# Two feed-forward networks behind chunked attention: from plain tile products to seven-product block form on pairs of tiles

**Trace summary.** The page is one execution under the profiler, slowest core; times in us unless marked ns, Lnnn a source line. Parts: engine busy times, 40 slices in busy tenths (PEclk is TensorE's granted clock), DMA queues, the critical chain, the costliest instruction groups (busy, mean ns, idle before and its releaser), DMA issues.

```text
span 1862.0 us, 25333 instructions
## 1 busy us (share of the span) xinstructions
PE 1827.6 (98%) x9864; PEld 1468.3 (79%) x9864; DVE 809.6 (43%) x1246; ACT 395.2 (21%) x644; POOL 130.1 (7%) x66
## 2 busy tenths in 40 slices
PE   7899999999999999999999999999999999999999
PEld 5678778878788777878788888878888788878887
DVE  5865646465656556564652222222222222222222
ACT  1222222222222222222221111111121112111111
POOL 5900000000000000001550000000000000000000
PEclk8999999999999999999999999999999999999999
DMA  8322222221213132213220201010100101010000
GB/s 182 113 52 63 37 69 45 63 52 41 58 34 80 35 80 35 64 23 136 90 68 1 68 1 68 1 69 0 37 31 1 69 0 68 0 69 1 23 1 23
DMA packets 208533, 90.86 MB, mean 49 GB/s; under 512 B 192032, under 2 KB 198176, under 8 KB 206368
## 3 DMA queue, kind: packets, MB, share of 16 engines
q1 hardware_dynamic: 204960, 63.99, 14.0%
q10 hardware_dynamic: 1152, 16.78, 2.1%
q0 software_dynamic: 2304, 8.39, 1.4%
HBM read 62.91 MB, written 26.21 MB: 48 GB/s over the span
## 4 chain that ended last, share of the span: by engine, by line
PE 94%; DVE 3%; SPq 1%; issue 1%; DMA 0%; ACT 0%; DVEq 0%
PE acc L336 37%; PE hb L336 36%; PE ab L336 16%; PE ab L374 2%; PE ab L350 2%; DVE tmp L674 1%; DVE hid L677 1%; SPq L203 1%; DVE tmp L652 0%; DMA kn<-in_k 0%; SPq L221 0%; PE acc L361 0%; DVE pt L663 0%; DVE total L648 0%; DVE total L646 0%
## 5 line engine op out<-in xcount | busy, mean ns | idle before, releaser
L336 PE MATMUL hb<-x,w 128*128 128x512 f32 x3024 | 749.6, 396 | 12.9 <-DVE kt L629 6.5
L336 PEld LDWEIGHTS hb<-x,w 128*128 128x128 f32 x3024 | 568.5, 188 | 151.3 <-DVE kt L629 8.6
L336 PE MATMUL acc<-hid,w 128*128 128x512 f32 x1728 | 433.7, 400 | 4.4 <-DVE hid L677 4.4
L336 PEld LDWEIGHTS acc<-hid,w 128*128 128x128 f32 x1728 | 321.9, 189 | 80.4 <-DVE hid L677 3.6
L336 PE MATMUL ab<-x,w 128*128 128x512 f32 x1296 | 319.6, 395 | 0.0
L336 PE MATMUL acc<-w,hid 128*128 128x512 f32 x1296 | 316.3, 395 | 0.0
L336 PEld LDWEIGHTS ab<-x,w 128*128 128x128 f32 x1296 | 243.6, 188 | 58.4
L336 PEld LDWEIGHTS acc<-w,hid 128*128 128x128 f32 x1296 | 243.4, 188 | 58.4
L674 DVE TENSOR_TENSOR tmp<-tmp 128x512 f32<-128x512 f32 x144 | 121.8, 846 | 303.0 <-ACT tmp L555 300.7
L722 DVE TENSOR_TENSOR tmp<-hb,tmp 128x512 f32<-128x512 f32 x108 | 74.7, 691 | 386.3 <-ACT tmp L599 386.3
L555 ACT ACTIVATE tmp<-hb 128x512 f32<-128x512 f32 x144 | 86.1, 598 | 588.5 <-PE hb L336 552.1
(11 more groups left out here) (32 smaller groups left out, 442.7 us busy)
## 6 DMA issues: line engine op xcount, KB each, us to landing
mid<-x ACTq DMA_DIRECT2D x8, 2048.0 KB, 6.4
x<-mid SPq DMA_DIRECT2D x8, 2048.0 KB, 7.8
vn<-in_v SPq DMA_DIRECT2D x72, 128.0 KB
qn<-in_q SPq DMA_DIRECT2D x128, 64.0 KB
kn<-in_k SPq DMA_DIRECT2D x128, 64.0 KB
out<-y_out SPq DMA_DIRECT2D x32, 256.0 KB
w_raw<-in_moe_w_in POOLq DMA_DIRECT2D x8, 512.0 KB, 4.8
w_raw<-in_moe_w_out POOLq DMA_DIRECT2D x8, 512.0 KB, 4.5
```

The lines of the kernel that those rows point to most:

```text
L336: mm = nc.tensor.matmul(dst, stat[a], mov[b], start=first and i == 0, stop=last and i == 2)
```

**Starting point.**

| | before |
|---|---|
| median of 3 runs | 1863.77 us (1862.56 to 1864.71) |
| span of the profiled execution | 1862.0 us |
| TensorE matmul busy (PE) | 1827.6 us, 98% |
| TensorE weight load busy (PEld) | 1468.3 us, 79% |
| VectorE busy (DVE) | 809.6 us, 43% |
| ScalarE busy (ACT) | 395.2 us, 21% |
| GpSimd busy (POOL) | 130.1 us, 7% |
| chain of waits that ended last | PE 94%, DVE 3% |
| DMA | 90.86 MB, mean 49 GB/s |

**Reference program.**

```python
# q, k, v: (8, 8, 576, 64)
scores = q_c @ k_c.T / sqrt(64)              # per chunk of 64 rows
attn = exp(scores - max(scores)); attn = attn / (sum(attn) + 1e-9)
x = (attn @ v_c)                             # as (4608, 512)
h = np.maximum(x @ w_in, 0.0)                # 512 -> 2048
x = h * h @ w_out                            # 2048 -> 512
g = x @ w_gate                               # 512 -> 1536
silu = g * (1.0 / (1.0 + np.exp(-g)))
out = silu * (x @ w_val) @ w_out2            # 1536 -> 512
```

**Change tried.** Every network product is now computed in blocks of 2x2 with seven block products instead of eight (Winograd's variant of Strassen's scheme). The two row blocks are two tiles, so tiles are taken in pairs, and the left-over rows are a pair of 256 columns. A "half" is one network on one pair; there are ten. The features in and out are split in two as well. For each half the kernel

- makes four sums of blocks of x on GpSimd and cuts the seven operands on ScalarE and VectorE,
- runs stages "in" and "out", twice each (half the hidden width at a time); one step of such a stage is six matmuls with one 256 KB piece of prepared weights,
- recombines the seven products: a bank is copied to SBUF by ScalarE and added to another bank by VectorE,
- makes three sums of the four hidden blocks per pair of 128-feature blocks, and cuts the seven operands of "out".

The weights are no longer resident. Their seven combinations are made once (sums on GpSimd, cut on ScalarE and VectorE or GpSimd), stored to DRAM (`wd`), and streamed through a ring of 16 pieces for every half. The first ten lots are made before the first products, the others during the halves of the first three pairs.

Attention runs for the whole first pair (eight units) before the networks; the other 28 units are woven in, the first 16 of them two per turn. The output of the second network comes out transposed, so TensorE turns it back (144 transposes of 128x128). The order of the halves is the first network on pairs 0 to 2, then alternately the second and the first. All loops are unrolled.

```diff
-    ROW = [(kind, f + lag) for f in range(F1) for kind, lag in (("H", LAG), ("O", 0))]
+    HALVES = [(0, 0), (1, 0), (2, 0), (0, 1), (3, 0), (1, 1), (4, 0), (2, 1), (3, 1), (4, 1)]
+    WIDTH = [COLS // 2 if p == LEFT else COLS for p, _ in HALVES]
+    QUADS = (w_in.shape[1] // (2 * P), w_gate.shape[1] // (2 * P))
+    NK = (QUADS[0] // 2, QUADS[1] // 2)
+    TURNS = (NK[0] // 2, NK[1])
+    IN_ORDER = ((0, 1), (0, 5), (1, 1), (1, 5), (0, 6), (0, 2), (1, 6), (1, 2),
+                (0, 7), (0, 3), (1, 7), (1, 3), (0, 4), (1, 4))
+    OUT_ORDER = (1, 2, 6, 5, 7, 4, 3)
+    RING, SRING = 16, 4
+    for key, count in (((0, 0, 0), 5), ((0, 0, 1), 5), ((0, 0, "out"), 8), ((0, 1, 0), 3), ((0, 1, 1), 3),
+                       ((1, 0, 0), 2), ((1, 0, 1), 3), ((1, 1, 0), 2), ((1, 1, 1), 3),
+                       ((2, 0, 0), 4), ((2, 0, 1), 4), ((2, 0, "out"), 4), ((2, 1, 0), 3), ((2, 1, 1), 3),
+                       ((3, 0, 0), 4), ((3, 0, 1), 2)):
+        MAKE[key] = range(n_made, n_made + count)
+    for key, count in ([((h, ch, j), 2) for h in range(2) for ch in range(2) for j in range(2)] +
+                       [((h, ch, j), 1) for h in range(2, 5) for ch in range(2) for j in range(2)]):
+        ATTEND[key] = list(range(n_unit, n_unit + count))
+    wd = nc.dram_tensor("wd", (N_LOTS, 7, P, 2, 2 * P), F32, kind="Internal").ap()
 # SyncE: the weight stream
+            def load_piece(t, lot, i, first):
+                if t >= RING:
+                    sp.wait_ge(step, t - RING + 1)
+                if first:
+                    for m in lotted(lot):
+                        sp.wait_ge(w_stored[stage_of(m)], 16 * times_of(m))
+                sp.dma_start(f32(ring[:, t % RING].rearrange("p c a n -> p (c a n)")),
+                             wd[lot, SLOT[i] - 1].rearrange("p c n -> p (c n)")).then_inc(w_loaded[t % RING], 16)
 # GpSimd: weight sums, hidden sums, x sums
+            def combine(m):
+                nc.gpsimd.tensor_tensor(raw[:, 4:6], raw[:, 0:1].to_broadcast([P, 2, P]), raw[:, 1:3],
+                                        ALU.subtract).then_inc(w_sum, 1)
+                nc.gpsimd.tensor_tensor(raw[:, 6], raw[:, 2], raw[:, 4], ALU.subtract).then_inc(w_sum, 1)
+                nc.gpsimd.tensor_tensor(raw[:, 7], raw[:, 3], raw[:, 6], ALU.subtract).then_inc(w_sum, 1)
+            def sum_quad(h, ch, j, kk):
+                nc.gpsimd.tensor_tensor(hsum[:, kk, :n], hid[:, kk, 2, :n], hid[:, kk, 3, :n], ALU.add).then_inc(h_sum, 1)
+                nc.gpsimd.tensor_tensor(hid[:, kk, 2, :n], hid[:, kk, 2, :n], hid[:, kk, 0, :n],
+                                        ALU.subtract).then_inc(h_sum, 1)
 # TensorE
+            def in_stage(h, ch):
+                for j in range(TURNS[f]):
+                    for s, (g, i) in enumerate(IN_ORDER):
+                        landed(t)
+                        in_waits(h, ch, j, g, i)
+                        for c in range(2):
+                            mm = product(dst[:, :n], [ring[:, t % RING, c, a, :] for a in range(2)],
+                                         [xo[:, i - 1, a, c, :n] for a in range(2)], c == 0, i in (1, 2, 5))
+                        mm.then_inc(step, 1)
+            def out_stage(h, ch):
+                for ii, i in enumerate(OUT_ORDER):
+                    for kk in range(NK[f]):
+                        landed(t)
+                        pe.wait_ge(s_lo, e + 1)
+                        for d in range(2):
+                            if kk == 0:
+                                out_waits(h, ch, i, d)
+                            mm = product(dst[:, :n], [ring[:, t % RING, d, a, :] for a in range(2)],
+                                         [sr[:, e % SRING, a, :n] for a in range(2)], kk == 0, i in (1, 2, 5, 4))
+                        mm.then_inc(step, 1)
 # ScalarE and VectorE: recombine a bank pair, cut an operand of "out"
+                nc.scalar.activation(ev[:, dst + g, :n], src[:, :n], ACT.Copy).then_inc(evac, 1)
+                nc.vector.tensor_tensor(dst, src[:, :n], ev[:, copy + g, :n], ALU.add).then_inc(c_sum, 1)
+                nc.scalar.activation(sr[:, no % SRING, 0, :n], raw_of(h, i, kk), ACT.Copy).then_inc(s_hi, 1)
+                nc.vector.tensor_tensor(sr[:, no % SRING, 1, :n], raw_of(h, OUT_ORDER[ii], kk),
+                                        f32(sr[:, no % SRING, 0, :n]), ALU.subtract).then_inc(s_lo, 1)
```

More of the change, by code:

```diff
@@ L47, in chunk_attention_two_ffn @@
     SLICES = P // SQ
+    SCALE = 1.0 / D ** 0.5
     PAIRS = B // 2
[L49 to L53, removed]
[L60 to L67 removed]
@@ new lines, in chunk_attention_two_ffn, with in_done, out_done, before_in @@
+    N_STEPS = n_step
+    def in_done(h, ch, j, s):
+        return STEP[h, ch, "in"] + 14 * j + s + 1
+    def out_done(h, ch, i, k):
+        return STEP[h, ch, "out"] + i * NK[FFN[h]] + k + 1
+    def before_in(h, ch, j):
+        if j:
+            return "in", h, ch, j - 1
+        if ch:
+            return "out", h, 0, 0
+        return ("out", h - 1, 1, 0) if h else (None, 0, 0, 0)
+    def entry_step(e):
+        for h in range(NH):
+            for ch in range(2):
+                i = e - ENTRY[h, ch]
+                if 0 <= i < 7 * NK[FFN[h]]:
+                    return STEP[h, ch, "out"] + i + 1
@@ new lines, in chunk_attention_two_ffn, with left_open, groups_of @@
+    assert n_unit == N_UNITS
+    def left_open(h, ch, j):
+        kind, hh, cc, jj = before_in(h, ch, j) if j != "out" else ("in", h, ch, TURNS[FFN[h]] - 1)
+        return ATTEND.get((hh, cc, jj), [])[1:] if kind == "in" else []
+    def groups_of(h):
+        return [(t, s) for t in range(2) for s in range(WIDTH[h] // P)]
+    O_FIRST, n_group = {}, 0
+    for h in range(NH):
+        if FFN[h] == 1:
+            O_FIRST[h] = n_group
+            n_group += len(groups_of(h))
+    N_GROUPS = n_group
@@ L153, in chunk_attention_two_ffn @@
[L153 to L162, removed]
@@ new lines, in chunk_attention_two_ffn @@
+        w_stored = [sem(f"w_stored{i}") for i in range(EARLY_SLOTS + LATE_SLOTS)]
+        w_loaded = [sem(f"w_loaded{i}") for i in range(RING)]
+        step = sem("step")
+        evac, c_sum = sem("evac"), sem("c_sum")
+        relu, hidden = sem("relu"), sem("hidden")
+        sig, glu = sem("sig"), sem("glu")
+        h_sum, h_sub = sem("h_sum"), sem("h_sub")
+        s_hi, s_lo = sem("s_hi"), sem("s_lo")
+        o_evac, o_more, o_sum = sem("o_evac"), sem("o_more"), sem("o_sum")
+        y_turned, y_copied, y_stored = sem("y_turned"), sem("y_copied"), sem("y_stored")
@@ L215, in load_v @@
+            def load_v(n):
+                p, t, c = unit_of(n)
+                if n < N_FIRST:
+                    if n >= 2:
+                        sp.wait_ge(weighed, n - 1)
+                else:
+                    sp.wait_ge(weighed, n)
                 for h2 in range(2):
-                    head, rows = 2 * c + h2, vn[half(h2), c % 2, :].rearrange("r (g d) -> r g d", d=D)
-                    if place is not None:
-                        src = of_tile(v)[place[0], place[1], head].rearrange("(g r) d -> r g d", r=CHUNK)
-                    else:
-                        src = left(v)[head].rearrange("b r d -> r b d")
@@ L221, in load_v @@
[L221 to L226, removed]
-                        if c + lead < UNITS:
-                            load(n + c + lead, here, c + lead)
-                        elif after != "none":
-                            load(n + c + lead, after, c + lead - UNITS)
-            sp.sem_inc(out_stored, OUTS)
-            load_qk(0, (0, 0), 0)
@@ new lines, in _ @@
+            for m in range(EARLY):
+                combine(m)
+                if m:
+                    cut_early(m - 1)
+                if EARLY_SLOTS <= m + 2 < EARLY:
+                    load_raw(m + 2)
+            cut_early(EARLY - 1)
+            x_s1(0)
+            x_s3(0)
+            x_s2(0)
+            x_s4(0)
+            for h, ch, kind in STAGES:
+                f = FFN[h]
+                if kind == "in":
+                    for j in range(TURNS[f]):
+                        ms = MAKE.get((h, ch, j), range(0))
+                        if ms:
+                            if ch == 0 and j == 0:
+                                pool.wait_ge(x_lo, 7 * h + 7)
+                            load_raw(ms[0])
+                        make(ms)
+                        for kk in ((2 * j, 2 * j + 1) if f == 0 else (j,)):
+                            sum_quad(h, ch, j, kk)
+                else:
+                    ms = MAKE.get((h, ch, "out"), range(0))
+                    if ms:
+                        load_raw(ms[0])
+                    make(ms)
+                    if ch:
+                        more(h, O_X1, 0, 0)
+                        if h + 1 < NH:
+                            x_s1(h + 1)
+                            x_s3(h + 1)
+                        more(h, O_U2, 0, 1)
+                        more(h, O_P5, 1, 1)
```

(216 more changed lines are left out.)

1198 lines of the change are left out of this document (731 added, 467 removed).

**After the run.** Change in run time: +28.7%.

The changed kernel takes 2395.98 us (median of 4 runs, 2393.84 to 2401.15) against 1863.63 us: ratio 1.287, 95% interval 1.284 to 1.290. The forecast was 1737 us, faster. The time lies far outside its range. The kernel before, run beside them, took 1862 to 1867 us, so a difference of 10 us between two of them says little.

The account below looks back on a forecast made before the run. The prediction took TensorE to bound the kernel, counting only its work and what newly makes it wait. 1622 us of TensorE work, 70 us of start and 45 us of waits summed to 1737 us, range 1665 to 1850.

Parts of the forecast that it names:

- The seven-product form: TensorE's work over the whole kernel: 1337 us full-width products, 200 us narrow ones, 65 us attention, 20 us transposes; 1622 us.
- Products of 256 columns: Left-over rows: 1428 products of 256 columns, with the 0.140 us of 128-column transposes as a floor, 200 us.
- Start of 70 us: Before dense products: eight attention units instead of four, and weight sums on GpSimd, about 70 us.
- Attention of 28 woven units: Under the networks: score and value products of 28 units, 64 at 0.036 us each, 65 us of TensorE work.
- TensorE waits 45 us: First two or three halves: VectorE's passes, about 175 us against TensorE's 175, slowed by GpSimd, make TensorE wait 45 us.
- The way to the other side: Every stage paced by GpSimd-slowed VectorE, DMA filled in first three halves: 1.2 times TensorE's time, 1900 us; slower given 0.10.

**Why the prediction was wrong.**

The main cause: the work around the products was costed by how long it keeps an engine busy, and it costs by how long engines that work in program order stand waiting in it. Making the weight pieces behind the networks costs 349 us (2047.1 us with it left out, 2396.0 with it). Cutting its passes to 8 of 128 columns in 50 of 58 portions ("half lots"), which takes 129 of the 214 us of their busy time, gives back only 59 us (2337.1 us). Four staging slots in place of two and an earlier start of GpSimd, with all the work kept, give back 209 us (2186.9 us). With the attention's passes reordered as well it is 339 us (2056.7 us). Of the 349 us, TensorE's waits for turned q and k of the attention are 144 us, its waits for operand cuts 67 us and its waits for loads of v 33 us: the making held VectorE and the load queue, and what stood behind it in their programs came late.

Against the sum of the prediction, term by term:

- *The seven-product form shortens TensorE's work to 1622 us with the attention.* Right in the main. With making and woven attention both left out the kernel took 1772.8 us, of which 99 us are the start and 11 the end. The ten halves (one network on one pair of tiles each) take 1660 us where the forecast has 1557 (1622 less 65 for the attention). Of the excess of about 100 us, TensorE's waits for VectorE's cuts of the hidden operands are 88 us in that run's trace.
- *Products of 256 columns at no less than 0.14 us, 200 us together.* Right in size, though 0.14 is no floor: in the kernel after, 336 of them kept TensorE busy 43.5 us, 0.13 us each, and the two left-over halves took 110 and 101 us, 211 together with their waits.
- *Start of 70 us.* Too short: the first product of a network began at 100.3 us. About 20 us of it was a queue order: the seventh unit's loads stood behind weight pieces that had to be stored first, and loading the units first gave 24 us.
- *Attention of 28 woven units: 65 us.* Mis-sized by a factor of four: it costs 274 us without the making (2047.1 against 1772.8 us). The 1792 products themselves kept TensorE busy 85 us, 0.048 us each instead of 0.036. The network products were busy 58 us longer. The rest are waits: 47 us more for turned q and k, 52 us more for ScalarE's bank copies and 37 us for turned probabilities. The units' transposes and softmax stood on VectorE in front of the block sums that TensorE's banks wait for. Interleaving them gave 102 us, shrinking them 113.
- *TensorE waits 45 us in the first two or three halves, because VectorE's 175 us of passes just match TensorE's.* This is the step that failed. The first three halves took 1034 us where the same halves take 529 with neither making nor woven attention. The work was counted nearly right: VectorE was busy 197 us in the first half, for a forecast of 175. But that half took 415 us. VectorE was busy only 175 of the 380 us from 120 to 500 us, and waited 142 us there at 24 cuts of weight pieces. The path that one half lot takes (store, load, sums and two cuts, 1 to 4.4 us each, over GpSimd, ScalarE, VectorE and the DMA, through two slots) was not followed. It takes 13.4 us a half lot in the first half, and there are 58.
- *The way to the other side: VectorE slowed by GpSimd in every stage, and a full DMA, 1900 us.* Named the right engines and the wrong mechanism. VectorE's cuts of hidden operands did take 1.04 us on average in 120 to 500 us, where the quickest take 0.68. But with making and woven attention left out they took 1.06 us in the same stretch, GpSimd's hidden and x sums running all the same, and every full half took 171 to 189 us. How much of the 88 us of waits above is GpSimd's doing was not tested. The DMA was 58% busy in the slow stretch, and no wait of TensorE in the kernel after names a weight piece.
- *Not in the forecast at all: the clock.* In the stretch where TensorE has gaps its mean granted clock is 0.76 (120 to 500 us). After an idle of 2.88 us, six products took 2.86 us at 367.66 us, at a granted clock of 0.52, so mostly at 1.2 GHz; six take 1.40 us by the 0.234 us each of the kernel before, whose granted clock was 1.00, at 2.4 GHz. The 7140 network products kept TensorE busy 1641 us in the kernel after and 1532 us with making and woven attention left out, 109 us less, as far as busy times, which are modelled, can tell. So part of the waits seems to be paid a second time. No run changed the clock alone.

The measured sum: 1773 us for the block form with its start, 274 us for the woven attention, 349 us for the weight making on top of it, 2396 us. The split depends on the order: added first, without the attention, the making costs 410 us.

**What to carry to other kernels.**

When background work is woven into the program of engines that also serve the critical path, cost one item of it as a chain: follow it through every engine and transfer, see which steps of two items the program's order and the buffers let overlap, and compare the period with the spacing of its places in the program. Here the chain of store, load and sums took 9.7 us an item at its shortest, though there were two slots, because none of the three overlapped with another, and 13.4 us on average, against some 4 us (five places in a turn of 14 steps of 1.4 us). In this kernel the sign of it was that nothing was full: TensorE busy 53%, VectorE 46%, ScalarE 32%, GpSimd 30% and the DMA 58% over 120 to 500 us. Having the item ready before the in-order engine came to it was worth more (209 us) than taking away 60% of its passes' time (59 us). Removing an eighth of the products can save at most an eighth of their time (here 215 of 1718 us), so what it adds has to be placed with that budget in mind.

**What the runs showed that I had not expected.**

- Shrinking the weight making's passes to 8 of 128 columns and leaving its waits gave 59 us of 349. Changing only order and buffering of the making and the attention, for all the same passes, gave 339 (2396.0 to 2056.7 us).
- Halving the ring of weight pieces from 16 to 8 cost nothing (2386.1 against 2396.0 us): a piece landed in 3.0 us, and one is used in 1.4 us.
- Streaming 311 MB of weights from DRAM again for every half held no product up: 188 GB/s at a 0.64 DMA share beside a TensorE at full clock (1700 to 1800 us), up to 321 GB/s in a slice of a left-over half, and no wait of TensorE for a piece.
- Moving TensorE's woven products to where their operands would be ready cut that wait from 72 to 27 us and made the kernel no faster (2046.5 against 2032.9 us), since the waits turned up at other steps.
